# Gated delta-rule attention with two MoE blocks: solved part, state and masked scores in buffers of their own, outputs as two groups of products

**Profile.** The page is one execution under the profiler, slowest core; times in us unless marked ns, Lnnn a source line. Parts: engine busy times, 40 slices in busy tenths (PEclk is TensorE's granted clock), DMA queues, the critical chain, the costliest instruction groups (busy, mean ns, idle before and its releaser), DMA issues.

```text
span 1096.2 us, 28781 instructions
## 1 busy us (share of the span) xinstructions
PE 1037.0 (95%) x12430; PEld 925.4 (84%) x12430; DVE 597.5 (55%) x1092; ACT 420.2 (38%) x705; POOL 433.2 (40%) x394
## 2 busy tenths in 40 slices
PE   5989998989889999999999999999989999999996
PEld 4878887878878888888888888887979999999995
DVE  7899888989825526235245245253533445444521
ACT  4666665666445422213223213222232334323310
POOL 8755555554322421422422413424243435344421
PEclk9999999999889999999999999999989999999998
DMA  8232333333404203100000000000053443344101
GB/s 201 69 91 77 87 97 87 84 99 91 146 17 139 80 8 144 30 29 8 23 29 8 22 29 1 1 30 1 22 198 106 154 162 108 87 137 161 54 16 28
DMA packets 41830, 81.11 MB, mean 74 GB/s; under 512 B 9455, under 2 KB 29695, under 8 KB 41688
## 3 DMA queue, kind: packets, MB, share of 16 engines
q1 hardware_dynamic: 36840, 68.62, 21.1%
q0 software_dynamic: 4864, 10.65, 3.5%
HBM read 65.07 MB, written 15.58 MB: 74 GB/s over the span
## 4 chain that ended last, share of the span: by engine, by line
PE 81%; DVE 11%; issue 3%; POOL 1%; DMA 1%; ACT 0%; SPq 0%; POOLq 0%; DVEq 0%; ACTq 0%
PE gps L1127 14%; PE vps L1127 13%; PE ops L1143 12%; PE ops L1229 12%; PE vps L1240 12%; DVE V L381 3%; PE gps L468 2%; DVE KQ L369 2%; PE vps L454 2%; PE ops L1164 2%; DVE US L402 2%; PE ops L514 2%; PE vps L458 2%; PE ops L454 1%; PE gps L1170 1%
## 5 line engine op out<-in xcount | busy, mean ns | idle before, releaser
L834 POOL TENSOR_TENSOR hl<-hf,hh 128x512 fp32r<-128x512 f32 x62 | 81.1, 1308 | 260.7 <-ACT hh L912 260.7
L1127 PE MATMUL gps<-XT,WG 128*128 128x512 f32 x648 | 163.9, 397 | 2.9 <-POOL XT L823 2.9
L1127 PE MATMUL vps<-XT,WG 128*128 128x512 f32 x648 | 158.9, 389 | 0.0
L1127 PEld LDWEIGHTS vps<-XT,WG 128*128 128x128 f32 x648 | 121.6, 188 | 25.3
L1127 PEld LDWEIGHTS gps<-XT,WG 128*128 128x128 f32 x648 | 120.2, 189 | 26.5 <-POOL XT L823 3.0
L1049 DVE TENSOR_TENSOR gs<-gps,sig 128x512 f32<-128x512 f32 x72 | 49.8, 691 | 151.3 <-ACT sig L905 151.3
L1108 DVE SCALAR_TENSOR_TENSOR h2l<-vps,h2h 128x480 fp32r<-128x480 f32 x64 | 42.1, 657 | 110.7 <-ACT h2h L943 110.7
L284 ACT ACTIVATE Tt<-vps 128x512 f16<-128x512 f32 x120 | 71.7, 598 | 79.4 <-PE vps L454 78.6
L1143 PE MATMUL ops<-WO,hh 128*128 128x400 f32 x480 | 97.6, 345 | 0.0
L943 ACT ACTIVATE h2h<-vps 128x480 fp32r<-128x480 f32 x64 | 36.5, 570 | 154.0 <-PE vps L1240 153.9
L1143 PEld LDWEIGHTS ops<-WO,hh 128*128 128x128 f32 x480 | 88.1, 188 | 5.0 <-POOL hl L834 0.3
(11 more groups left out here) (182 smaller groups left out, 2078.2 us busy)
## 6 DMA issues: line engine op xcount, KB each, us to landing
raw<-in_w_experts SPq DMA_DIRECT2D x32, 768.0 KB, 6.4
kvraw<-in_k SPq DMA_DIRECT2D x24, 192.0 KB, 2.5
kvraw<-in_v SPq DMA_DIRECT2D x24, 192.0 KB, 2.5
x<-Y SPq DMA_DIRECT2D x48, 96.0 KB, 2.3
xr<-x SPq DMA_DIRECT2D x24, 192.0 KB, 2.4
KQ<-in_k_feat SPq DMA_DIRECT2D x22, 192.0 KB, 3.0
KQ<-in_q_feat SPq DMA_DIRECT2D x22, 192.0 KB, 3.7
x<-yo SPq DMA_DIRECT2D x5, 768.0 KB, 3.7
```

Of the source, the lines that this page charges most:

```text
L834: pool.tensor_tensor(low(n), hf[:, f % 2], high(n), ALU.subtract).then_inc(hl_done, 1)
L1127: mm = pe.matmul(out, WG[:, f // 4, 2 * lo + which, k*512+(f%4)*128:k*512+(f%4+1)*128], X[:, par, k], start=(k == 0 and i == 0), stop=(k = ...
```

**Starting point.**

- median of 3 runs: 1101.29 us (1094.86 to 1104.49)
- the profiled execution, its own time: 1098.1 us
- its span: 1096.2 us
- granted TensorE clock, mean: 0.986
- TensorE (PE) busy: 1037.0 us, 95% of the span, 12430 matmul instructions
- VectorE (DVE) busy: 597.5 us, 55%, 1092 instructions
- ScalarE (ACT) busy: 420.2 us, 38%, 705 instructions
- GpSimd (POOL) busy: 433.2 us, 40%, 394 instructions

**Reference program.**

```python
for t in range(S):                                   # S = 768, D = 48
    kt, vt, bt = k_n[:, :, t], v[:, :, t], beta[:, :, t, None]
    y[:, :, t] = einsum('bhd,bhde->bhe', q[:, :, t], state)
    v_old = einsum('bhde,bhd->bhe', state, kt)
    state = state + bt * einsum('bhd,bhe->bhde', kt, vt - v_old)
x = y.reshape(B * S, H * D)
x = moe(x, ...)         # RMS norm, gated block 384 -> 1536 -> 384
out = moe2(x, ...)      # one of 8 experts for each token
```

**Modification.** Three buffers replace two. P holds the masked scores of both heads of a unit on all 128 partitions, U the solved part, S the state; KQ keeps keys and queries without the index g. So the mask of a quarter is one VectorE operation of 128 partitions where it was two of 64; `state` is one of 112 partitions (0 to 111, with the 16 between the two heads) where it was two of 48; `u_copy` is one ScalarE operation of 128 partitions where it was two of 64. The semaphore counts follow. `chain_y` is now two groups for each half: part 0 multiplies P by U for all 8 units, part 1 multiplies queries by S for all 8 units and adds to the same place in PSUM. Before, a part was 4 units of stacked products. The clearing of gaps in KQ by VectorE and of US by GpSimd falls away but for buffer 0 of S.

```diff
-    KQ = place("KQ", [128, NBUF, 2, 2, NP, C], Map.WG)
+    KQP = place("KQP", [128, NBUF, 4, NP, C], Map.WG); KQ = KQP[:, :, 0:2]; P = KQP[:, :, 2]
-    USall = place(...); US = [USall[:, :, h] for h in range(2)]
+    USall = place(...); U = [USall[:, :, h, 0] for h in range(2)]; S = [USall[:, :, h, 1] for h in range(2)]
...
         def load_q(n, g):
-            if n < NBUF: sp.wait_ge(kq_clear, n + 1)
-            sp.dma_start(KQ[home[g], n % NBUF, g, 1], q_feat[n, g]).then_inc(kq_in[n % NBUF], 16)
+            sp.dma_start(KQ[home[g], n % NBUF, 1], q_feat[n, g]).then_inc(kq_in[n % NBUF], 16)
...
-            for g in range(2):
-                act.activation(US[h][rows[g], b, g], split(chn[h][rows[g], 0:HP*D], HP), ACT.Copy).then_inc(u_cp[h], 1)
+            act.activation(U[h][:, b], split(chn[h][:, 0:HP*D], HP), ACT.Copy).then_inc(u_cp[h], 1)
...
-        for b in range(NBUF):
-            dve.memset(KQ[GAP, b, 1, 1], 0.0).then_inc(kq_clear, 1)
...
-            for g in range(2):
-                dve.tensor_tensor(KQ[rows[g], b, g, 1, ug], wide[rows[g], q, :, 1], upper[rows[g]].unsqueeze(1).to_broadcast([C, HQ, C]), ALU.mult).then_inc(bank_read[q], 1)
+            dve.tensor_tensor(P[:, b, ug], wide[:, q, :, 1], upper.unsqueeze(1).to_broadcast([128, HQ, C]), ALU.mult).then_inc(bank_read[q], 1)
...
-            for g in range(2):
-                dve.tensor_tensor(US[h][home[g], (b + 1) % NBUF, g], split(chn[h][home[g], 0:HP*D], HP), US[h][home[g], b, g], ALU.add).then_inc(s_done[h], 1)
+            dve.tensor_tensor(S[h][both, (b + 1) % NBUF], split(chn[h][both, 0:HP*D], HP), S[h][both, b], ALU.add).then_inc(s_done[h], 1)
...
         def chain_y(m, b, h, part):
-            if left(m, 1): pe.wait_ge(s_done[h], 2 * m + 2)
-            else: pe.wait_ge(u_cp[h], 2 * m + 2)
+            if part == 0:
+                if left(m, 1): pe.wait_ge(s_done[h], m + 1)
+                else: pe.wait_ge(u_cp[h], m + 1)
+            else: pe.wait_ge(yp_mm[h], m + 1)
             pe.nop(nofuse=True)
-            for u in range(part * HQ, (part + 1) * HQ):
+            for u in range(HP):
                 for g in range(2):
-                    mm = pe.matmul(chn[h][rows[g], u*D:(u+1)*D], KQ[span[g], b, g, 1, h*HP+u], US[h][span[g], b, g, u], start=True, stop=True)
-            if part == 1: mm.then_inc(y_mm[h], 1)
+                    if part == 0: mm = pe.matmul(chn[h][rows[g], u*D:(u+1)*D], P[rows[g], b, h*HP+u], U[h][rows[g], b, u], start=(u == 0), stop=False, skip_group_check=True)
+                    else: mm = pe.matmul(chn[h][rows[g], u*D:(u+1)*D], KQ[home[g], b, 1, h*HP+u], S[h][home[g], b, u], start=False, stop=True, skip_group_check=True)
+            mm.then_inc((yp_mm if part == 0 else y_mm)[h], 1)
```

More of the change, by code:

```diff
@@ L63, in attention @@
     home = [slice(C, C + D), slice(0, D)]
-    span = [slice(0, C + D), slice(0, 2 * C)]
-    GAP = slice(32, C)
+    both = slice(0, C + D)
     HQ = HP // 2
@@ L86, in attention @@
     R = [sb(f"R{h}", [128, HP, D]) for h in range(2)]
-    USall = place("US", [128, NBUF, 2, 2, HP, D], Map.XR); US = [USall[:, :, h] for h in range(2)]
+    USall = place("US", [128, NBUF, 2, 2, HP, D], Map.XR); U = [USall[:, :, h, 0] for h in range(2)]; S = [USall[:, :, h, 1] for h in range(2)]
     Y = [place(f"Y{h}", [128, HP, D], Map.YT + h * 1536) for h in range(2)]
@@ L92, in attention @@
     chn = [ops[:, 2 + h] for h in range(2)]
-    const_in = sem("const_in"); masks_in = sem("masks_in"); kq_first = sem("kq_first"); const16 = sem("const16"); kq_clear = sem("kq_clear"); hl_clear = sem("hl_clear"); us_clear = sem("us_clear"); v_preset = sem("v_preset")
+    const_in = sem("const_in"); masks_in = sem("masks_in"); kq_first = sem("kq_first"); const16 = sem("const16"); hl_clear = sem("hl_clear"); us_clear = sem("us_clear"); v_preset = sem("v_preset")
     k_in = ring("k_in"); v_in = ring("v_in"); kq_in = ring("kq_in")
@@ L100, in attention @@
     e_mm = sem2("e_mm"); e_cp = sem2("e_cp"); c_mm = sem2("c_mm"); t1_done = sem2("t1_done")
-    ks_mm = sem2("ks_mm"); r_done = sem2("r_done"); rs_done = sem("rs_done"); u_mm = sem2("u_mm"); u_cp = sem2("u_cp"); s_mm = sem2("s_mm"); s_done = sem2("s_done"); y_mm = sem2("y_mm");
+    ks_mm = sem2("ks_mm"); r_done = sem2("r_done"); rs_done = sem("rs_done"); u_mm = sem2("u_mm"); u_cp = sem2("u_cp"); s_mm = sem2("s_mm"); s_done = sem2("s_done"); y_mm = sem2("y_mm"); yp_mm = sem2("yp_mm")
     y_out = sem2("y_out")
@@ L129, in load_kf @@
         def load_kf(n, g):
-            sp.dma_start(KQ[home[g], n % NBUF, g, 0], k_feat[n, g]).then_inc(kq_in[n % NBUF], 16)
+            sp.dma_start(KQ[home[g], n % NBUF, 0], k_feat[n, g]).then_inc(kq_in[n % NBUF], 16)
         def load_q(n, g):
-            if n < NBUF: sp.wait_ge(kq_clear, n + 1)
-            sp.dma_start(KQ[home[g], n % NBUF, g, 1], q_feat[n, g]).then_inc(kq_in[n % NBUF], 16)
+            sp.dma_start(KQ[home[g], n % NBUF, 1], q_feat[n, g]).then_inc(kq_in[n % NBUF], 16)
         def load_v(n, h):
@@ L145, in sync @@
             for g in range(2):
-                sp.dma_start(KQ[home[g], 0, g, 0, units(h)], k_feat[0, g][:, units(h)]).then_inc(done, 16)
-                if h == g == 0: sp.wait_ge(kq_clear, 1)
-                sp.dma_start(KQ[home[g], 0, g, 1, units(h)], q_feat[0, g][:, units(h)]).then_inc(done, 16)
+                sp.dma_start(KQ[home[g], 0, 0, units(h)], k_feat[0, g][:, units(h)]).then_inc(done, 16)
+                sp.dma_start(KQ[home[g], 0, 1, units(h)], q_feat[0, g][:, units(h)]).then_inc(done, 16)
         for h in range(2): load_k(1, h)
@@ L248, in gpsimd @@
         for h in range(2):
-            pool.memset(US[h][:, 0], 0.0).then_inc(us_clear, 1)
+            pool.memset(S[h][:, 0], 0.0).then_inc(us_clear, 1)
         values(0, 0, 0)
         values(1, 1, 0)
-        for h in range(2):
-            pool.memset(US[h][:, 1:NBUF, 1], 0.0).then_inc(us_clear, 1)
         def body(n, b, rnd, par):
@@ L431, in body @@
                 else: next(late)
-            if chain and I(n, 2): dve.wait_ge(us_clear, 4)
             for h in range(2):
@@ L462, in gram @@
             pe.wait_ge(kq_first if n == h == 0 else kq_in[b], rnd * 64 + 64)
-            if h == 1: pe.wait_ge(bank_read[q], n * 4 + 2)
-            elif not I(n, 1): pe.wait_ge(bank_read[q], n * 4)
+            if h == 1: pe.wait_ge(bank_read[q], n * 2 + 1)
+            elif not I(n, 1): pe.wait_ge(bank_read[q], n * 2)
             pe.nop(nofuse=True)
@@ L467, in gram @@
                 for g in range(2):
-                    mm = pe.matmul(wide[rows[g], q, u], KQ[home[g], b, g, 0, h*HP+q*HQ+u], KQ[home[g], b, g, :, h*HP+q*HQ+u], start=True, stop=True)
+                    mm = pe.matmul(wide[rows[g], q, u], KQ[home[g], b, 0, h*HP+q*HQ+u], KQ[home[g], b, :, h*HP+q*HQ+u], start=True, stop=True)
             mm.then_inc(gp_mm[q], 1)
@@ L507, in chain_ks @@
         def chain_ks(m, b, h):
-            pe.wait_ge(s_done[h], 2 * m)
+            pe.wait_ge(s_done[h], m)
             pe.wait_ge(y_cp[h], m)
@@ L513, in chain_ks @@
                 for g in range(2):
-                    mm = pe.matmul(chn[h][rows[g], u*D:(u+1)*D], KQ[home[g], b, g, 0, h*HP+u], US[h][home[g], b, g, u], start=True, stop=True)
+                    mm = pe.matmul(chn[h][rows[g], u*D:(u+1)*D], KQ[home[g], b, 0, h*HP+u], S[h][home[g], b, u], start=True, stop=True)
             mm.then_inc(ks_mm[h], 1)
@@ L525, in chain_s @@
         def chain_s(m, b, h):
-            pe.wait_ge(u_cp[h], 2 * m + 2)
+            pe.wait_ge(u_cp[h], m + 1)
             pe.nop(nofuse=True)
@@ L530, in chain_s @@
                 for g in range(2):
-                    mm = pe.matmul(chn[h][home[g], u*D:(u+1)*D], kraw[rows[g], b, h*HP+u], US[h][rows[g], b, g, u], start=True, stop=True)
+                    mm = pe.matmul(chn[h][home[g], u*D:(u+1)*D], kraw[rows[g], b, h*HP+u], U[h][rows[g], b, u], start=True, stop=True)
             mm.then_inc(s_mm[h], 1)
         def chain_y(m, b, h, part):
-            if left(m, 1): pe.wait_ge(s_done[h], 2 * m + 2)
-            else: pe.wait_ge(u_cp[h], 2 * m + 2)
+            if part == 0:
+                if left(m, 1): pe.wait_ge(s_done[h], m + 1)
+                else: pe.wait_ge(u_cp[h], m + 1)
+            else: pe.wait_ge(yp_mm[h], m + 1)
             pe.nop(nofuse=True)
-            for u in range(part * HQ, (part + 1) * HQ):
+            for u in range(HP):
                 for g in range(2):
-                    mm = pe.matmul(chn[h][rows[g], u*D:(u+1)*D], KQ[span[g], b, g, 1, h*HP+u], US[h][span[g], b, g, u], start=True, stop=True)
-            if part == 1: mm.then_inc(y_mm[h], 1)
+                    if part == 0: mm = pe.matmul(chn[h][rows[g], u*D:(u+1)*D], P[rows[g], b, h*HP+u], U[h][rows[g], b, u], start=(u == 0), stop=False, skip_group_check=True)
+                    else: mm = pe.matmul(chn[h][rows[g], u*D:(u+1)*D], KQ[home[g], b, 1, h*HP+u], S[h][home[g], b, u], start=False, stop=True, skip_group_check=True)
```

(1 more changed line is left out.)

**Estimate beforehand.** TensorE and VectorE were taken to share the attention part's limit. Waits (minus 1.4 to 1.8 us) plus products (1.0 to 1.8) gave minus 9 to plus 4 us over 11 chunks, likeliest minus 2: 1099 us, range 1088 to 1110.

**Outcome.** The edit cost 1.5% of the run time.

The changed kernel takes 1117.63 us, the median of 3 runs (1115.07 to 1118.98), against 1101.29 us. The ratio is 1.015, with a 95% interval of 1.0114 to 1.0187: slower by 1.1 to 1.9%, and outside the predicted range. The profiled execution took 1117.63 us, its span is 1115.8 us against 1096.2 us.

What follows compares the result with a forecast made beforehand.

Steps and rivals of the forecast that it cites:

- the one from waits to time: Attention chunks: shorter VectorE work ends TensorE's waits for it, giving back about 1.4 us, perhaps a few tenths more.
- What goes from VectorE: Attention chunks: four mask operations (1.7 us) and two state operations (1.1 us) go, 2.8 us of a chunk.
- The waits given back: TensorE's waits ahead of level 4 and the outputs, mostly in a chunk's second half: minus 1.4 to 1.8 us a chunk.
- The products: Output groups on TensorE: four of 32 instructions a chunk, 0.85 to 1.06 us each, adding 1.0 to 1.8 us.
- Each of 11 chunks the same: Attention part: the chunk's sum, minus 0.8 to plus 0.4 us, taken over 11 chunks as minus 9 to plus 4 us.
- The way to a slower kernel: TensorE becomes the only limit, no VectorE saving returns: 11 times 1.3 us added, 1115 us; slower by over 1% got 0.17.

**Why the prediction was wrong.**

The prediction was 1099 us, between 1088 and 1110; the kernel took 1117.63 us, 16 us more than before. The main cause is the doubled number of output products on TensorE, 64 for a chunk instead of 32: with the merged buffers and operations but 32 output products a chunk took 23.09 us, with 64 it took 25.27 us, and before the change 23.98 us. These and the sums below are means or totals over the nine inner chunks, those between the first and the last two.

The step that failed is the one from waits to time: the prediction took the waits for VectorE that go, 1.4 to 1.8 us a chunk, as time saved. They went, but TensorE's own stops grew by nearly as much, and the cost of the products was left without anything against it. A stop is idle time of TensorE of over 0.15 us before which the trace shows nothing that it waits for.

1. What goes from VectorE, 2.8 us a chunk: right. In nine chunks its busy time fell from 192.9 to 167.5 us, 2.8 us a chunk.
2. The waits given back, 1.4 to 1.8 us a chunk: right as waits, wrong as time. Waits of TensorE for VectorE and ScalarE fell from 14.7 us to nothing, 1.6 us a chunk. That a wait that goes shortens the chunk by its length does not hold. With 32 output products and the merged operations the chunk became only 0.89 us shorter: the waits were down by 14.4 us, and stops were up from 6.0 to 13.1 us. With 64 products and the VectorE operations split again, a chunk took 25.12 us, against 25.27 us with them merged: beside 64 products the merging gained nothing.
3. The products, plus 1.0 to 1.8 us a chunk: right as busy time, short as a cost. A group of 32 instructions took 0.94 to 1.07 us to the next block, as forecast, and TensorE's busy time rose by 13.5 us in nine chunks, 1.5 us a chunk. Products and stops together made the chunk with 64 products 2.2 us longer than that with 32. Neither width nor rows made the price: 8 columns instead of 48 left a group of 32 instructions at 1.08 us against 1.11, and 64 rows instead of 112 or 128 left a group of 16 at 0.58 us against 0.60. In all of them a pair of matmul instructions, one for each head, starts every 58 ns, and 32 pairs more are 1.9 us a chunk.
4. What had no term: TensorE's own stops. The trace before had them, 6.0 us in nine chunks and 7.5% of the chain that ended last, with a stop of 1.61 us in the middle of a group; they were taken as given. They lie one block of 256 instructions apart (126 matmuls with their weight loads) or several. 11 were seen before the change and 38 after, at about 52 and 56 borders of blocks. Why a border costs a stop at one place and none at another is open: the kernel before once ran 546 matmuls, over four borders, with neither a wait nor a stop. Summed for a chunk of the changed kernel: minus 1.6 (waits), plus 1.5 (busy), plus 1.5 (stops, 6.0 to 19.8 us) gives plus 1.4, and 1.29 us was measured.
5. Each of 11 chunks the same: wrong. The last two, which share TensorE with the first products of the MoE part, took 57.4 us instead of 49.0. Products and their share of stops account for some 4 us at the price of the inner chunks (twice 2.2). TensorE also spent 23.9 instead of 17.1 us of this stretch at 1.2 GHz, a mean clock of 0.79 instead of 0.83, which costs 3.4 us at most; these two are estimates. Three profiled runs with 64 output products of 48 columns a chunk and no waits added took 57.4, 53.6 and 60.5 us here at 0.79, 0.81 and 0.72, three with 32 such products 49.0, 49.2 and 47.8 us at 0.83, 0.83 and 0.86. The first and the last of the former ran the same program, so 3 us of such a difference can be chance. That the products draw the clock down there was not tried by itself.

The way to a slower kernel that the prediction named, TensorE as the only limit with nothing of VectorE's saving returned and 1115 us, came within 3 us of the time, and it had been given little chance. Part of that is luck: its 1.3 us a chunk were the products alone, while the 1.29 us measured are waits gone, products and stops together, and of the last two chunks' 8.4 us it had 2.6.

That blocks of 256 instructions are the unit was tried directly: with 32 instructions (waits that were long fulfilled) added in each chunk, distances between stops became 485, 613 and 235 matmuls; with the 16 that the added instructions stand for they are 501, 629 and 251, 3.98, 4.99 and 1.99 times 126. The Trainium skill ("Advanced Engine Details and Errata", section "ISA Cache") has the same unit: a cache line of 16 KB holds 256 instructions. The trace agrees, with stops about 126 matmuls and 126 weight loads, or a multiple of that, apart.

What stays open is how far the supply alone sets the pace. With the clock near 1.00 the inner chunks of the four kernels with merged operations or 64 products took 4.03 to 4.10 us for each 126 matmuls (207.82 us over 6499 matmuls, 211.50 over 6503, 227.45 over 7094, 226.04 over 7072), the kernel before 4.18 us (215.86 over 6499). That looks like one pace, but it is no fixed one: single blocks of the changed kernel took 3.73 to 4.47 us, and no run fed the same products from fewer instructions. Nor was the transfer of the instructions simply late: by the records of the instruction queue, the packet that came last before a stop of the changed kernel had mostly landed about 1 us before the stop began, and the next was fetched about 1.3 us after the stop's end. Which packet a stop waits for, if any, is not shown.

**What to carry to other kernels.**

Where TensorE runs a stream of small products, count its instructions before anything else: a float32 product is two matmuls and two weight loads, and splitting 32 products of 112 or 128 rows into 64 of half the rows cost 2.2 us a chunk, against 0.9 us that six VectorE operations fewer had saved. Look for "issue" stops in the middle of groups at distances that are multiples of one number of instructions; when waits for another engine are removed, expect such stops to grow into part of the room (here about half: 14.4 us of waits went, 7.1 us of stops came, with 32 products). Check after a change also the stretches where the clock is already below full; there the same added work costs more.

**What the runs showed of the hardware.**

- TensorE's stops without a wait lie at borders of blocks of 256 instructions of its stream, though not at every border: 38 stops in 227 us of the changed kernel with some 56 borders, 0.16 to 1.9 us each, 19.8 us in all.
- Narrow products can cost more than wide ones: with 8 columns instead of 48 in the output products the mean granted clock of the nine inner chunks fell from 0.99 to 0.81, and a chunk went from 25.3 to 27.9 us, though a group of them at the full clock took no longer.
- A semaphore wait of TensorE whose count was reached long ago is not free: with 32 instructions of 64 such waits added, TensorE stood idle for 2.9 us or more, 90 ns for an instruction.
- Empty instructions written into the kernel need not be in the program that runs; the length of the built program and the packets of the instruction queue tell.
- Small float32 products, each with weights of its own, have a price for each pair of matmul instructions and not for rows or columns: in the output groups a pair, one for each head, starts every 58 ns at the full clock, with 48, 64 and 112 rows and with 8 and 48 columns, and every 107 ns at 1.2 GHz. The two of a pair mostly start 2 to 7 ns apart in the groups of 64 or 48 rows.
